# Two small constants moved, so that x, h and the split weights begin at 160 modulo 512 bytes

**Trace summary.** The page is one execution under the profiler, slowest core; times in us unless marked ns, Lnnn a source line. Parts: engine busy times, 40 slices in busy tenths (PEclk is TensorE's granted clock), DMA queues, the critical chain, the costliest instruction groups (busy, mean ns, idle before and its releaser), DMA issues.

```text
span 1485.4 us, 24790 instructions
## 1 busy us (share of the span) xinstructions
PE 1425.4 (96%) x8646; PEld 1135.0 (76%) x8646; DVE 906.6 (61%) x1135; ACT 688.0 (46%) x1376; POOL 478.4 (32%) x424
## 2 busy tenths in 40 slices
PE   7887887999999999999999999999999999999998
PEld 4665665788888888888888888888877888888886
DVE  8989888533433343333433343335489989899887
ACT  8888899411111111111211111112377777777775
POOL 8988999411010110110100101101154434344332
PEclk9888889899999999999999999999999999999999
DMA  4443444211011011110110111101100000000011
GB/s 152 137 140 125 135 146 141 90 36 36 15 43 35 15 35 42 36 35 14 36 42 14 35 35 31 46 14 36 36 0 21 21 0 22 21 21 0 1 64 64
DMA packets 24263, 73.12 MB, mean 49 GB/s; under 512 B 4128, under 2 KB 4256, under 8 KB 24224
## 3 DMA queue, kind: packets, MB, share of 16 engines
q1 hardware_dynamic: 24080, 72.64, 14.9%
q10 hardware_dynamic: 144, 0.00, 0.0%
HBM read 63.15 MB, written 4.77 MB: 46 GB/s over the span
## 4 chain that ended last, share of the span: by engine, by line
PE 84%; ACT 8%; issue 4%; DVE 4%; POOL 0%; DVEq 0%; ACTq 0%; POOLq 0%
PE ps L1042 40%; PE ps L1052 39%; ACT r_late L503 4%; ACT a_half L527 2%; PE ps L1015 1%; PE ps L1019 1%; PE ps L987 1%; DVE a_half L757 1%; DVE k_sc L710 1%; ACT a_sb L521 1%; ACT x_hi L549 1%; ACT a_sb L541 0%; PE ps L974 0%; PE ps L1000 0%; DVE state L771 0%
## 5 line engine op out<-in xcount | busy, mean ns | idle before, releaser
L1042 PE MATMUL ps<-x_hi,w_split 128*128 (+1 forms) x1728 | 588.1, 394 | 0.0
L1052 PE MATMUL ps<-h_hi,w_split 128*128 128x512 f32 x1728 | 581.7, 390 | 3.2 <-POOL h_lo L458 3.2
L796 DVE SCALAR_TENSOR_TENSOR h_lo<-ps,h_hi 128x512 fp32r<-128x512 f32 x192 | 132.8, 692 | 490.5 <-ACT h_hi L602 490.3
L602 ACT ACTIVATE h_hi<-ps 128x512 fp32r<-128x512 f32 x192 | 114.8, 598 | 644.2 <-PE ps L1042 644.1
L1052 PEld LDWEIGHTS ps<-h_hi,w_split 128*128 128x128 f32 x1728 | 324.4, 188 | 81.7 <-POOL h_lo L458 6.7
L1042 PEld LDWEIGHTS ps<-x_hi,w_split 128*128 128x128 f32 x1728 | 323.4, 187 | 77.9 <-issue 0.2
L1042 PE MATMUL ps<-x_lo,w_split 128*128 (+1 forms) x864 | 340.5, 394 | 0.0
L1052 PE MATMUL ps<-h_lo,w_split 128*128 128x512 f32 x864 | 339.5, 393 | 0.0
L422 POOL TENSOR_TENSOR w_split<-w_raw,w_split 128x512 f32 (+1 forms) x72 | 102.0, 1418 | 700.8 <-ACT w_split L554 700.8
L458 POOL TENSOR_TENSOR h_lo<-h_ang,h_hi 128x512 fp32r<-128x512 f32 x96 | 126.3, 1316 | 263.7 <-ACT h_hi L624 263.7
L396 POOL TENSOR_TENSOR r_sc<-rk,pw_up 48x256 f32<-48x256 f32 x192 | 190.7, 1007 | 17.8 <-PE ps L974 3.9
(11 more groups left out here) (83 smaller groups left out, 1185.0 us busy)
## 6 DMA issues: line engine op xcount, KB each, us to landing
rk<-rk_groups SPq DMA_DIRECT2D x24, 768.0 KB, 4.4
vv<-v_groups SPq DMA_DIRECT2D x24, 512.0 KB, 3.4
p_bc<-p_rows SPq DMA_DIRECT2D x48, 256.0 KB, 3.2
w_raw<-w_up SPq DMA_DIRECT2D x12, 768.0 KB, 4.8
w_raw<-w_dn SPq DMA_DIRECT2D x12, 768.0 KB, 5.4
out<-acc SPq DMA_DIRECT2D x5, 768.0 KB, 3.7
x_raw<-y_sb SPq DMA_DIRECT2D x36, 96.0 KB, 2.4
x_raw<-y_sb SPq DMA_DIRECT2D x12, 64.0 KB, 2.0
```

The lines of the kernel that those rows point to most:

```text
L602: nc.scalar.activation(h_hi[k % HB][:, :], ps[:, k % 2, :], ACT.Relu).then_inc(relu_hi, 1)
L796: nc.vector.scalar_tensor_tensor(h_lo[k % HB][:, :], ps[:, k % 2, :], 0.0, h_hi[k % HB][:, :].bitcast(F32), ALU.max, ALU.subtract).then_in ...
L1042: last = nc.tensor.matmul(ps[:, k % 2, :], up(parity, w, i, k % FT), x[:, i, ds(col, TB)], start=i == 0 and n == 0, stop=i == KT - 1 and n ...
L1052: last = nc.tensor.matmul(ps_acc[half][:, m, :], down(parity, w, ft, m), h[k % HB][:, :], start=ft == 0 and n == 0, stop=ft == FT - 1 and ...
```

**Starting point.**

| | before |
|---|---|
| median of three runs | 1486.41 us |
| profiled execution, its own time | 1487.54 us |
| its span | 1485.4 us, 24790 instructions |
| TensorE matmul busy | 1425.4 us (96%), 8646 matmuls |
| TensorE weight load busy | 1135.0 us (76%) |
| VectorE, ScalarE, GpSimd busy | 906.6, 688.0, 478.4 us |
| chain that ended last | PE 84%, ACT 8%, issue 4%, DVE 4% |
| mean granted TensorE clock | 0.980 |

**Computes.**

```python
# attention: r, k, v of (4, 8, 768, 48), w and u of (8, 48)
for t in range(S):
    cur = einsum('bhd,bhe->bhde', u[None] * kt, vt)
    y[:, :, t] = einsum('bhd,bhde->bhe', rt, state + cur)
    state = w[None, :, :, None] * state + einsum('bhd,bhe->bhde', kt, vt)
# experts: x (3072, 384), w1 (4, 384, 1024), w2 (4, 1024, 384)
p = domain_probs / (domain_probs.sum(-1, keepdims=True) + 1e-09)
for e in range(E):
    h = maximum(x @ w1[e], 0.0)
    out += p[:, e:e + 1] * (h @ w2[e])
# gated layer: w_in (384, 2048), w_out (2048, 384)
h = x @ w_in
return (h * cos(h)) @ w_out
```

**Change tried.**

`half_pi`, 32 bytes in each partition, is allocated ahead of `x_hi`, and `round_sb`, 32 bytes too, behind all other tiles. No instruction is changed. Every tile from `x_hi` to `ang_tmp` begins 32 bytes later, and every tile behind the two constants 32 bytes earlier. `x_hi` and `x_lo` then begin at 160 modulo 512 bytes, and so do the rings of h and the split weights.

```diff
+        half_pi = sb("half_pi", [128, 1])
         x_hi = sb("x_hi", [128, KT, N], F32R)
         x_lo = sb("x_lo", [128, KT, N], F32R)
         w_raw = sb("w_raw", [128, WCOLS])
@@ -118,8 +119,6 @@
         h_raw = [sb(f"h_raw{i}", [128, TB]) for i in range(HB)]
         h_ang = [sb(f"h_ang{i}", [128, TB]) for i in range(HB)]
         ang_tmp = sb("ang_tmp", [128, TB])
-        half_pi = sb("half_pi", [128, 1])
-        round_sb = sb("round_sb", [128, 1])
...
         p_sb = sb("p_sb", [128, E, N // 128])
+        at[0] = max(at[0], end)
+        round_sb = sb("round_sb", [128, 1])
```

**Effect.** New time over old: 0.9844, so faster.

The kernel takes 1463.76 us after the change (median of six runs, 1460.25 to 1467.79), beside 1487.47 us before (six runs, 1483.86 to 1489.60): a ratio of 0.9844, 95% interval 0.9823 to 0.9865, so 23.7 us or 1.6% faster.

A forecast was written before the change was run, and what follows sets the result against it. TensorE was taken as the bound from 300 us to the end, the other engines before; 1486.4 - 11.5 (saved by up products) = 1475 us. Predicted 1475.5 us, between 1460 and 1493, with chance 0.47 for faster.

The forecast's parts named there:

- The cause: Up and down products: a matmul is cheaper when streamed operand and weights begin at the same address modulo 512 bytes.
- what an up product saves: Each of 2592 up products, with x_lo and x_hi, saves 4.4 ns: 11.5 us, all on the path.
- the equal rates of the two layers: From 300 us on: 230 ns a matmul in both stretches, VectorE 37% or 89% busy, so other engines do not set it.
- the time up to the first up product: The first 270 us, bound by the other engines, were left as they are: no change.
- The way to slower: Down products at 160 become as dear as up products, which gain nothing: adds 11.5 us, gives 1498 us; slower 0.23.
- The way to no change: The 4.4 ns comes from something other than addresses, such as PSUM banks: stays at 1486 us; within 0.3%, chance 0.30.

**Why the prediction was right in its cause and short in its size.**

**The cause was right.** The prediction took the difference between up products (x against the weights) and down products (h against the weights) for a matter of the distance, modulo 512 bytes, between the operand that TensorE streams and the weights, and said that agreement is the cheaper case. That is the main cause of the measured 23.7 us: the two layers behind attention, where TensorE does these products, became 20 us shorter, from 1209.7 to 1189.7. With x, h and weights all at 128, at 160 or at 192 a matmul takes 226.7 ns and the two layers 1190 us, whichever address it is. With x moved to 160 alone, as far as the change moves it, an up product still takes 2.11 us for nine matmuls and the kernel 1481.75 us. With the weights alone put 64 bytes away from x and h, both products pay and the kernel takes 1495.09 us, 0.7% slower than before. That the measure is 512 bytes is not shown: every slice of these tiles begins a multiple of 512 bytes from the start of its tile, and with distances of 0, 32 and 64 a measure of 128 or 256 bytes would come out the same.

**What the price is.** Steadily out of step (the stream and the weights begin at different addresses modulo 512), a matmul of 512 columns takes 233.3 ns instead of 226.7, on average 6.7 ns more, at the same granted clock of 1.00. It is the same for 32 and for 64 bytes of distance. Weight loads lie under the stream: this is TensorE in the kernel before, the first row two matmuls, the second a weight load that starts and ends while they run (start us, us, engine).

```profile
801.16 0.63 PE L1042 MATMUL ps<-x_hi,w_split 128*128 128x512 f32 x2
801.40 0.19 PEld L1042 LDWEIGHTS ps<-x_lo,w_split 128*128 128x128 f32 x1
```

The load itself keeps its 187 to 188 ns in step and out of step; the matmul's record grows from 389 to 394 ns. Where in the chip the two reads meet is not shown. The Trainium skill, "TensorE: Matmul & The Clock Gate", section "Step-by-step: what each phase is for", gives TensorE two independent read ports of SBUF, one for the stream and one for the weights, so that a load takes no read bandwidth from the running matmul. By that rule no distance between them would matter; the trace agrees that the two overlap, and differs on the rest by 6.7 ns a matmul.

**The term that was mis-sized: what an up product saves.** The prediction took the 229 ns of a down product as the price of agreement and so 4.4 ns a matmul as the gain, 11.5 us over 2592 up matmuls. But 229 was a mean over two parts. The first five matmuls of a down product still bore the up product before them (232 ns each), and only the last four ran at the true price of 226.7 ns. An average over a product hid a floor that stood in the same timeline. The up matmul saves 233.3 - 226.7 = 6.7 ns, and the down matmul, which was to save nothing, 2.2 ns. By these two the sum is 2592 x 6.7 + 2592 x 2.2 = 23.1 us. When h was put 64 bytes away in place of x, the same transition appeared in the up products, behind down products that paid in full: it follows the slow product. The forecast of 1475.5 us was 12 us too long; that 1463.76 us still lies between the stated 1460 and 1493 is luck, for no term of the prediction gave the range its 15 us of room below the sum.

**Something was given back in the gated layer.** The two layers became 20 us shorter, not 23.1. Worked out from the starts of their 5184 matmuls, the first 3456, as many as the expert layer has, take 801.9 us before and 786.5 after: 15.4 us, all that they save at a mean of 4.4 ns. The other 1728, to the end of the kernel, should have saved 7.7 us and saved 4.7 (408.0 and 403.3). There VectorE is busy 90.55 of 100 us, and the down products have to wait for GpSimd's low part of h. These are weight loads of the down products, before and after; behind the second bar stands the idle time before them, and how much of it that part of h ended:

```profile
L1052 PEld LDWEIGHTS ps<-h_hi,w_split 128*128 128x128 f32 x1728 | 324.4, 188 | 81.7 <-POOL h_lo L458 6.7
L1053 PEld LDWEIGHTS ps<-h_hi,w_split 128*128 128x128 f32 x1728 | 324.3, 188 | 76.7 <-POOL h_lo L459 9.1
```

They wait 9.1 us where they waited 6.7. Matmul by matmul, of the 3.0 us given back 1.0 fall on the first 244 of these 1728, 1.8 on the next 1100, none on the 350 behind those and 0.3 on the last 34. The chain that ended last says the same: TensorE's share fell from 84% to 66%, and VectorE (4% to 9%), GpSimd (0% to 5%) and issue (4% to 14%) came in. The prediction had read from the equal rates of the two layers that other engines set nothing in either; that held for the price of before and failed for the lower one.

**What was left out: attention.** The prediction took the time up to the first up product as unchanged. In the one profile of each kernel it is 7.2 us shorter. Over eight layouts it began between 267.8 and 281.7 us, without an order by layout (268.5 and 275.4 us with all three in step at 160 and at 192), and by and large the later, the lower the mean granted clock of the span (0.994 and 0.990 at the two earliest, 0.977 at the latest). The clock differs within attention: from 60 to 90 us it was 0.77 in the profile before and 0.94 in the one after, while the stretches read between 300 and 1450 us show 1.00 in both. It also scatters between runs of one kernel: the kernel before has a span of 1475.8 us at a mean clock of 0.993 and of 1488.7 at 0.980. At one clock the two kernels lie about as far apart as their layers: 1477.7 and 1458.1 us, 19.6 apart, at 0.994, and 1484.2 and 1462.3, 21.9 apart, at 0.982. So most of the 7.2 us goes with the clocks of the two profiled runs (0.980 and 0.994). Whether the change moves attention by a us or two beside that stays open: the interval of the measured gain is 20 to 26 us, and the layers account for 20.

**The rivals.** The way to slower was that 160, no multiple of 64, might be a dear address in itself. It is not: 160 costs what 128 and 192 cost, 226.7 ns. The way to no change was that the 4.4 ns might come from something other than addresses, such as the banks of PSUM. With h moved 64 bytes away from x and the weights, and all banks as they were, the prices changed places: up products at 228.9 ns, down products at 233.3.

**What to carry to other kernels.**

Where TensorE is the bound and every matmul brings its own weights, as here with 128 by 128 weights and 512 columns of float32, let the streamed operand and the weights begin at the same address modulo 512 bytes, as far as their slices keep it; a constant of 32 bytes between two big tiles is enough to lose it. Before a mean is taken as the price of a product, look at its matmuls one by one: the transition from a slow neighbour can hide the floor, and the floor is what the repaired product will run at. When the bound engine gets faster in all stages, ask in each stage how close the next engine is: here VectorE at 90% took back part of the gain in the gated layer.

**What the runs showed of the hardware.**

- The rate of a matmul that loads weights beneath it depends on the distance between stream and weights, here counted modulo 512 bytes: 226.7 ns at 0, 233.3 to 233.4 ns at 32 and at 64 bytes below the weights. Other distances, streams above the weights, and whether 128 or 256 bytes is the true measure were not tried.
- After a slow product the next one, in step, needs up to five matmuls to reach its rate when the distance was 64 bytes (20 ns in all), and one matmul when it was 32 (232.5 ns, then 226.7).
- 226.7 ns is still more than the Trainium skill gives: "TensorE: Matmul & The Clock Gate", section "Wait — 56ns, not 53.3ns?", has 215.7 ns from start to start for back-to-back matmuls of 512 columns at the high clock. No run here shows what the other 11 ns are.
